# Low weight parts cut by TensorE and ScalarE, powers summed by a transfer, new orders

## The chip, the cores and the metric

One core of a Trainium2 chip runs the whole program. The metric is the device time of one execution in microseconds; the kernel before takes 1121.36 us (median of three runs, 1120.89 to 1123.05). One more execution was taken by the hardware profiler and took 1120.52 us, with a span of 1118.6 us from its first to its last instruction.

## The reference

Three parts follow one another: a linear attention with a complex decay, one token after the other, and two feed-forward layers over the 3072 tokens.

```python
# attention, B=4, H=8, S=768, D=48
for t in range(S):
    ar, ai = (a_re_n[:, :, t, :, None], a_im_n[:, :, t, :, None])
    new_re = ar * S_re - ai * S_im
    new_im = ar * S_im + ai * S_re
    kv = np.einsum('bhd,bhe->bhde', k[:, :, t], v[:, :, t])
    S_re, S_im = (new_re + kv, new_im)
    y[:, :, t] = np.einsum('bhd,bhde->bhe', q[:, :, t], S_re)
# first layer: 384 -> 2048 -> 384
h = x @ w_in
g = np.where(h >= 1, h, np.where(h <= -1, 0.0, (h + 1) ** 2 / 4))
x = g @ w_out
# second layer: 384 -> 1536 -> 384, after a division by the root mean square
xn = x / rms * rms_g
g = xn @ w_gate
out = (g / (1 + exp(-g)) * (xn @ w_val)) @ w_out2
```

`a_re_n` and `a_im_n` are the decay scaled to a magnitude of at most 0.999.

## The kernel before

**Tiling.** The attention and the first layer run as one stage over 8 halves of a sequence (384 tokens each, `h` or `half` in the code), each of three chunks of 128 tokens. For every half VectorE (DVE) makes the running products of the decay: it scales the decay (`dve_scale`, `dve_normalise`), multiplies along blocks of 16 tokens (`dve_block`), over the blocks (`dve_totals`, `dve_level`) and applies the result (`dve_apply`), which gives the powers of the decay. Queries are multiplied by them (`dve_q`) and keys by their inverse (`dve_kk`, `dve_k`); both go to DRAM and come back turned. The inverse needs the sum of the squares of real and imaginary part of the powers: ScalarE (ACT) squares (`act_power`, into two tiles), DVE adds (`dve_power`), ACT takes the reciprocal by logarithm and exponential (`act_power_inverse`), DVE refines it (`dve_invert`). With the turned keys and queries TensorE (PE) does each chunk's attention in tile `f_turn`: `pe_kt` turns the keys, `pe_a` the scores, which DVE masks (`dve_mask`), `pe_y` the result, `pe_st` the state that the next chunk adds to its own. The result goes through ACT (`act_y`), DRAM and back into the one tile `f_xf`, and ACT and DVE cut it into two parts, `f_x_hi` and `f_x_lo`.

**Two parts.** The layers' products are exact enough only as three single-pass products of such parts: high by high, low by high, high by low (`moe_up`, `moe_down`). So each weight is also cut. The 16 pieces of `w_in` (8) and `w_out` (8), 128 x 768 each, go through a ring of three slots, `f_stage`: SP loads a piece once the low part of the piece three before is made, ACT copies the high part (L104), DVE subtracts (L111) and signals `w_cut`. The first layer multiplies a half's 16 column groups (`pe_up` into three banks, `pe_down` into three accumulators), 9 products of 384 columns each. The first `pe_up` of the stage needs the first piece's low part and `x_lo` of all three chunks of half 0; the later ones of that half need their own pieces. Between them ACT (`act_up`, `act_g_hi`) and DVE (`dve_g`, `dve_g_lo`) make the activation.

**Order.** Every engine works off a list that is written out: SP_ORDER, PE_ORDER, DVE_ORDER and ACT_ORDER (L204 to L413). An entry names a function, its chunk or range and, last, its half; "up", "d0", "d12", "g", "lo", "hi" and ACT's "up" go through the layer's 128 column groups in turn. Each engine waits in its own order, by semaphores. GpSimd (POOL) issues, from half 1 on, one transfer that adds the squares of the decay into `f_wrk` (`pool_sum_squares`). PE_ORDER holds 70 products of 128 columns under "warm" (`pe_warm`, L962) between the attention pieces of half 0; nothing reads their result.

**After it.** The second stage (names with `s_`) works 512 tokens at a time and is bound by PE; the change does not touch it but for the place of its first pieces ("next", "up_cut") in the lists.

## Time and profile before

| | |
|---|---|
| median of three runs | 1121.36 us |
| profiled execution | 1120.52 us, span 1118.6 us |
| first product of the first layer | 122.62 us after the start |
| busy: PE, DVE, ACT, POOL | 1012.4, 680.3, 516.7, 41.5 us |
| mean granted clock of PE | 0.987 of 2.4 GHz |

Times in the rows are microseconds from the start of the span unless marked ns. A group of instructions is shown by its line, engine and operation, the tile written, an arrow and the tiles read. "Idle before" is what the engine stood still ahead of the instruction and what ended it. Busy time is no proof of a bound: it counts a wait inside a full queue as nothing, and which wait ends last has to be read in each stretch.

### The profile page before, as it was taken

How to read it: one execution, taken by the hardware profiler on the slowest of the kernel's cores; microseconds unless marked ns; L12 is line 12 of the kernel's file. 1: busy time of each engine (PE TensorE's matmuls, PEld its weight loads, DVE VectorE, ACT ScalarE, POOL GpSimd, SP SyncE). 2: the span in 40 equal slices, each digit the busy share in tenths (PEclk: the TensorE clock that was granted, in tenths of full speed). 3: DMA queues.
4: the chain of work that ended last, by engine and by line, in shares of the span. 5: the costliest groups of instructions: out<-in, count | busy, mean ns of one | idle time of the engine just before them, and what ended most of it. 6: DMA issues, size and time to landing. Idle time of an engine off the chain costs nothing.

```text
span 1118.6 us, 15456 instructions
## 1 busy us (share of the span) xinstructions
PE 1012.4 (91%) x5972; PEld 912.3 (82%) x5972; DVE 680.3 (61%) x1291; ACT 516.7 (46%) x831; POOL 41.5 (4%) x41
## 2 busy tenths in 40 slices
PE   0067599999999999999999999999999999999997
PEld 0066498999899998999999988888888888888886
DVE  5989989999899989994333653423324224233221
ACT  5524476585757566564445753323233223232211
POOL 0000000000000000000000116000000000000000
PEclk9998699999999999999999999999999999999999
DMA  4574562717555364544212522010010100000000
GB/s 170 151 214 135 169 192 80 238 44 216 145 151 174 116 189 122 149 126 125 88 43 71 163 92 72 1 57 1 1 57 0 42 14 0 29 1 1 29 1 30
DMA packets 78440, 103.38 MB, mean 92 GB/s; under 512 B 4898, under 2 KB 60962, under 8 KB 77474
## 3 DMA queue, kind: packets, MB, share of 16 engines
q1 hardware_dynamic: 70226, 81.81, 24.0%
q10 hardware_dynamic: 7136, 16.52, 4.4%
q0 software_dynamic: 1008, 4.13, 2.1%
q8 instruction: 43, 0.70, 0.3%
q14 instruction: 27, 0.22, 0.1%
HBM read 65.28 MB, written 33.03 MB: 88 GB/s over the span
## 4 chain that ended last, share of the span: by engine, by line
PE 58%; DVE 3%; ACT 2%; DMA 2%; issue 1%; POOL 0%; ACTq 0%; DVEq 0%
PE s_val L1481 13%; PE s_gate L1481 13%; PE s_acc L1462 13%; PE f_acc L454 7%; PE f_up L445 7%; PE f_turn L995 1%; DMA f_up_stage<-w_val 1%; DMA f_big<-aP 1%; PE f_turn L1026 1%; PE f_turn L1013 1%; PE f_turn L1009 1%; PE s_sum L1403 0%; DMA f_wrk<-f_wrk 0%; ACT f_ramp L680 0%; PE f_turn L979 0%
## 5 line engine op out<-in xcount | busy, mean ns | idle before, releaser
L1433 DVE TENSOR_TENSOR s_silu<-s_silu,s_val 128x512 f32<-128x512 f32 x72 | 49.4, 686 | 234.2 <-PE s_val L1481 234.2
L445 PE MATMUL f_up<-f_x_hi,f_wi_hi 128*128 128x384 f32 x384 | 131.5, 342 | 18.6 <-DVE f_x_lo L905 18.6
L454 PE MATMUL f_acc<-f_g_hi,f_wo_hi 128*128 128x384 f32 x384 | 135.6, 353 | 9.2 <-DVE f_g_lo L915 9.1
L445 PE MATMUL f_up<-f_x_hi,f_wi_lo 128*128 128x384 f32 x384 | 129.3, 337 | 0.0
L445 PE MATMUL f_up<-f_x_lo,f_wi_hi 128*128 128x384 f32 x384 | 129.2, 336 | 0.0
L454 PE MATMUL f_acc<-f_g_hi,f_wo_lo 128*128 128x384 f32 x384 | 129.1, 336 | 0.0
L454 PE MATMUL f_acc<-f_g_lo,f_wo_hi 128*128 128x384 f32 x384 | 128.9, 336 | 0.0
L680 ACT ACTIVATE f_ramp<-f_up,f_consts 128x384 f32<-128x384 f32 x128 | 73.6, 575 | 99.0 <-PE f_up L445 95.3
L1411 ACT ACTIVATE s_g_hi<-s_silu 128x512 fp32r<-128x512 f32 x72 | 45.5, 632 | 158.9 <-DVE s_silu L1433 158.9
L910 DVE SCALAR_TENSOR_TENSOR f_ramp<-f_ramp,f_up 128x384 f32<-128x384 f32 x128 | 70.0, 548 | 66.1 <-ACT f_ramp L683 66.0
L1409 ACT ACTIVATE s_silu<-s_gate 128x512 f32<-128x512 f32 x72 | 43.0, 597 | 131.5 <-PE s_gate L1481 131.4
L687 ACT ACTIVATE f_g_hi<-f_ramp 128x384 fp32r<-128x384 f32 x128 | 66.3, 521 | 76.8 <-DVE f_ramp L910 71.8
L445 PEld LDWEIGHTS f_up<-f_x_hi,f_wi_hi 128*128 128x128 f32 x384 | 72.7, 189 | 19.3 <-issue 18.2
L1462 PE MATMUL s_acc<-s_g_hi,s_wd_hi 128*128 128x512 f32 x216 | 86.1, 399 | 0.0
L1481 PE MATMUL s_gate<-s_x_lo,s_wg_hi 128*128 128x512 f32 x216 | 85.1, 394 | 0.0
L1481 PE MATMUL s_val<-s_x_lo,s_wv_hi 128*128 128x512 f32 x216 | 85.1, 394 | 0.0
L1481 PE MATMUL s_gate<-s_x_hi,s_wg_hi 128*128 128x512 f32 x216 | 84.6, 392 | 0.0
L1481 PE MATMUL s_val<-s_x_hi,s_wv_hi 128*128 128x512 f32 x216 | 84.6, 392 | 0.0
L454 PEld LDWEIGHTS f_acc<-f_g_hi,f_wo_hi 128*128 128x128 f32 x384 | 72.3, 188 | 14.9 <-DVE f_g_lo L915 13.0
L1462 PE MATMUL s_acc<-s_g_lo,s_wd_hi 128*128 128x512 f32 x216 | 84.1, 389 | 0.0
L1462 PE MATMUL s_acc<-s_g_hi,s_wd_lo 128*128 128x512 f32 x216 | 84.1, 389 | 0.0
L1481 PE MATMUL s_val<-s_x_hi,s_wv_lo 128*128 128x512 f32 x216 | 83.9, 389 | 0.0
(131 smaller groups left out, 2051.8 us busy)
## 6 DMA issues: line engine op xcount, KB each, us to landing
qd<-f_qpk SPq DMA_DIRECT2D x24, 384.0 KB, 3.3
kd<-f_kpk SPq DMA_DIRECT2D x24, 384.0 KB, 4.2
f_qT<-qd SPq DMA_DIRECT2D x23, 384.0 KB, 3.9
f_kT<-kd SPq DMA_DIRECT2D x23, 384.0 KB, 3.4
f_big<-aP ACTq DMA_DIRECT2D x6, 1152.0 KB, 8.8
f_kk<-kP SPq DMA_DIRECT2D x8, 576.0 KB, 6.1
f_qraw<-qP SPq DMA_DIRECT2D x24, 192.0 KB, 3.3
f_v<-vP SPq DMA_DIRECT2D x24, 192.0 KB, 4.8
```

The lines of the kernel that those rows point to most:

```text
L445: last = nc.tensor.matmul(dst, w[:, i, k, :], xs[:, k, :], start=(k == 0 and w is wi[0] and xs is x[0]), stop=(k == KT - 1 and w is wi[1]))
L454: last = nc.tensor.matmul(acc[k][:, :], w[:, i, k * P:(k + 1) * P], g[:, t % LAG, :], start=(i == 0 and w is wo[0] and g is g_hi), stop=(i ...
L680: nc.scalar.activation(z, up[t % UP_BANKS][:, :], ACT.Relu, bias=consts[:, 0:1], scale=0.5)\
L687: nc.scalar.activation(g_hi[:, t % LAG, :], ramp[:, t % LAG, :], ACT.Copy).then_inc(g_hi_done, 1)
L910: nc.vector.scalar_tensor_tensor(out=ramp[:, t % LAG, :], in0=ramp[:, t % LAG, :], scalar=1.0, in1=up[t % UP_BANKS][:, :], op0=ALU.min, op ...
L995: last = nc.tensor.matmul(turn[half][:, g * CH:(g + 1) * CH], keys(n)[:, head, :], queries(n)[:, head, :], start=True, stop=True)
L1009: nc.tensor.matmul(turn[0][64 * b:64 * b + D, g * CH:(g + 1) * CH], state[:, head * D:(head + 1) * D], queries(n)[:, head, :], start=True, ...
L1409: nc.scalar.activation(silu[:, i % LAG, :], ps_gate[i % 2][:, :], ACT.Silu).then_inc(silu_done, 1)
L1411: nc.scalar.activation(g_hi[:, i % LAG, :], silu[:, i % LAG, :], ACT.Copy).then_inc(g_hi_done, 1)
L1433: nc.vector.tensor_tensor(silu[:, i % LAG, :], silu[:, i % LAG, :], ps_val[i % 2][:, :], ALU.mult)\
L1462: mm = nc.tensor.matmul(acc[k][:, :], w[:, i, k * P:(k + 1) * P], x[:, i % LAG, :], start=(i == 0 and w is wd_hi and x is g_hi), stop=(i = ...
L1481: last = nc.tensor.matmul(ps[i % 2][:, :], w[:, k, cols], x[par][:, k, :], start=(k == 0 and w is hi and x is x_hi), stop=(k == KT - 1 and ...
```

## The change

Three things are done otherwise, and all four lists are written anew.

- **Low parts of the weights.** PE makes them in the six banks of the layer: for each half of a piece (384 columns) a product of the piece with the identity (`f_ident`, full precision, several passes) and one of its high part with the negative identity (`f_minus`, new, made once by DVE), added in the bank (`pe_cut`). ACT copies the two halves out (`act_cut_lo`) and signals `w_cut`. DVE's 16 subtractions go. As the banks are those of the layer, the first `pe_up` now waits for all 16 pieces.
- **Squares of the powers.** From half 1 on POOL issues a transfer that adds one square into the other (`pool_sum_powers`), and DVE's addition goes; `act_power_inverse` waits for that transfer. Half 0 stays with DVE.
- **Unread products.** `pe_warm` goes.

The core of the diff, without the four lists of which a few lines stand here:

```diff
@@ -204,214 +204,217 @@
 PE_ORDER = [
-    ("warm", 24, 2, 0), ("kt", 0, 0), ("a", 0, 0, 0), ("a", 0, 1, 0), ("warm", 6, 0), ("y", 0, 0), ("st", 0, 0),
...
+    ("cut", 0, 1, 0), ("cut", 1, 2, 0), ("cut", 2, 3, 0), ("cut", 3, 4, 0), ("cut", 4, 5, 0), ("cut", 5, 6, 0),
...
@@ -477,6 +480,7 @@
         consts = sb("consts", [P, 3])
+        minus = sb("minus", [P, P], F32R)
         safe = sb("safe", [P, KT + 1])
@@ -492,7 +496,7 @@
         scan_link = sem("scan_link")
-        dma_summed = sem("dma_summed")
+        dma_summed, p_dma_summed = sem("dma_summed"), sem("p_dma_summed")
         p_squared, p_summed, p_logged, p_exped = [sem(n) for n in ("p_squared", "p_summed", "p_logged", "p_exped")]
@@ -506,12 +510,37 @@
         flag_mm, flag_cp, flag_st = sem("flag_mm"), sem("flag_cp"), sem("flag_st")
-        load_w, cut_hi, cut_lo, w_cut, n_w, _ = split_weights(
+        load_w, cut_hi, _, w_cut, n_w, _, w_hi_done = split_weights(
             nc, ctx, "f", moe_parts(w_in, w_out, wi, wo), stage, 3, 2 * GT)
-        load_up, cut_up_hi, cut_up_lo, up_cut, n_up, _ = split_weights(
+        load_up, cut_up_hi, cut_up_lo, up_cut, n_up, *_ = split_weights(
             nc, ctx, "u", [(w_gate, flat(up_w[0]), flat(up_w[1])), (w_val, flat(up_w[2]), flat(up_w[3]))],
             up_stage, 3, 2 * GT)
         assert n_up <= NF1
+        cut_banks = acc + up
+        cut_mm = sem("cut_mm")
+        def halves(n):
+            parts = []
+            for src, hi, lo in moe_parts(w_in, w_out, wi, wo):
+                parts += [(hi[:, c:c + GT], lo[:, c:c + GT]) for c in range(0, src.shape[1], GT)]
+            return [(stage[:, n % 3, j * GT:(j + 1) * GT], *parts[2 * n + j], cut_banks[2 * (n % 3) + j])
+                    for j in range(2)]
+        def pe_cut(pe, first, end):
+            for n in range(first, end):
+                pe.wait_ge(w_hi_done, n + 1)
+                wait(pe, w_cut, n - 2)
+                for w, hi, _, bank in halves(n):
+                    nc.tensor.matmul(bank[:, :], ident[:, :], w, start=True, stop=False)
+                    nc.tensor.matmul(bank[:, :], minus[:, :], hi, start=False, stop=True).then_inc(cut_mm, 1)
+        def act_cut_lo(act, first, end):
+            for n in range(first, end):
+                act.wait_ge(cut_mm, 2 * n + 2)
+                for _, _, lo, bank in halves(n):
+                    last = nc.scalar.activation(lo, bank[:, :], ACT.Copy)
+                last.then_inc(w_cut, 1)
         def chunk(h, c):
@@ -642,7 +671,10 @@
             lanes = chunk_lanes(y1_flat, first, end)
-            act.wait_ge(p_summed, NCH * h + end)
+            if h == 0:
+                act.wait_ge(p_summed, end)
+            else:
+                act.wait_ge(p_dma_summed, 16 * h)
             nc.scalar.activation(lanes, chunk_lanes(big[:, NIM, :], first, end), ACT.Ln).then_inc(p_logged, end - first)
@@ -701,6 +733,8 @@
                 cut_hi(act, *rest)
+            elif what == "w_lo":
+                act_cut_lo(act, *rest)
             elif what == "set":
@@ -734,6 +768,10 @@
             pool.dma_start(wrk[:, 0, :], wrk[:, 1, :], accum_op=ALU.add).then_inc(dma_summed, 16)
+        def pool_sum_powers(pool, h):
+            pool.wait_ge(p_squared, 2 * NCH * (h + 1))
+            pool.dma_start(big[:, NIM, :], y1_flat, accum_op=ALU.add).then_inc(p_dma_summed, 16)
         def dve_mul_add(dve, at, m, factor, three, out):
@@ -831,13 +869,15 @@
         def dve_power(dve, h, first, end):
-            dve.wait_ge(p_squared, 2 * (NCH * h + end))
-            lanes = chunk_lanes(big[:, NIM, :], first, end)
-            nc.vector.tensor_tensor(lanes, lanes, chunk_lanes(y1_flat, first, end), ALU.add)\
-              .then_inc(p_summed, end - first)
+            if h == 0:
+                dve.wait_ge(p_squared, 2 * end)
+                lanes = chunk_lanes(big[:, NIM, :], first, end)
+                nc.vector.tensor_tensor(lanes, lanes, chunk_lanes(y1_flat, first, end), ALU.add)\
+                  .then_inc(p_summed, end - first)
             if h % 2 == 1 and end == NCH:
                 last = big[:, NIM, SLOT - LANES + NB - 1::NB]
-                dve.wait_ge(p_summed, NCH * (h + 1))
+                dve.wait_ge(p_dma_summed, 16 * h)
                 for i, (op, bound) in enumerate(((ALU.is_ge, SAFE_POWER), (ALU.is_le, 2.0))):
                     wait(dve, safe_done, 2 * (h // 2) + i)
@@ -916,9 +956,7 @@
         def dve_piece(dve, half, what, *rest):
-            if what == "w_lo":
-                cut_lo(nc.vector, dve, *rest)
-            elif what in ("q", "k", "mask", "xlo", "state"):
+            if what in ("q", "k", "mask", "xlo", "state"):
                 c, *rest = rest
@@ -959,12 +997,6 @@
-        def pe_warm(pe, n, from_k=0):
-            wait(pe, k_done, from_k)
-            for _ in range(n):
-                nc.tensor.matmul(up[0][:, 0:P], ident[:, :], ident[:, :], start=True, stop=True)
         def pe_kt(pe, n):
@@ -1030,8 +1062,8 @@
             s, i = t // NF1, t % NF1
-            if s == 0:
-                pe.wait_ge(w_cut, i // 2 + 1)
+            if t == 0:
+                pe.wait_ge(w_cut, n_w)
             if i == 0:
@@ -1041,8 +1073,6 @@
                 pe.wait_ge(g_lo_done, t + 1)
-                if s == 0:
-                    pe.wait_ge(w_cut, n_w // 2 + i // 2 + 1)
             if i == 0:
@@ -1055,8 +1085,8 @@
         def pe_piece(pe, half, what, *rest):
-            if what == "warm":
-                pe_warm(pe, *rest)
+            if what == "cut":
+                pe_cut(pe, *rest)
             else:
@@ -1112,8 +1142,11 @@
                                     pattern=[[1, BLK], [BLK, CB]], channel_multiplier=-1).then_inc(masks_done, 1)
-            for h in range(1, STEPS):
-                pool_sum_squares(pool, h)
+            for h in range(1, STEPS + 1):
+                if h < STEPS:
+                    pool_sum_squares(pool, h)
+                if h > 1:
+                    pool_sum_powers(pool, h - 1)
             second["gpsimd"](pool)
@@ -1135,7 +1168,8 @@
             nc.vector.tensor_copy(mask[:, :], turn[0][:, 0:P]).then_inc(mask_done, 1)
-            dve.wait_ge(mask_done, 1)
+            nc.vector.tensor_scalar(minus[:, :], ident[:, :], -1.0, None, ALU.mult).then_inc(mask_done, 1)
+            dve.wait_ge(mask_done, 2)
             dve_run(dve)
@@ -1143,7 +1177,7 @@
             nc.tensor.matmul(turn[0][:, 0:P], at[:, 0, :], at[:, 1, :], start=True, stop=True).then_inc(mask_mm, 1)
-            pe.wait_ge(mask_done, 1)
+            pe.wait_ge(mask_done, 2)
             pe_run(pe)
```

PE, ahead of the first product of the layer (`f_up<-f_x_hi,f_wi_hi` at L445, now L477). Before, from the result of chunk 2 (the last of half 0) to the first layer product:

```order
L1013 MATMUL f_turn<-f_at,f_v 48x128 x2
L1026 MATMUL f_turn<-f_v,f_ktok 96x48 x8
L966 MATMUL f_up<-f_ident 128x128 x10
L445 MATMUL f_up<-f_x_hi,f_wi_hi 128x384
L445 MATMUL f_up<-f_x_lo,f_wi_hi 128x384
```

Now, from the scores of chunk 0 to those of chunk 1 (`f_spare` holds chunk 1's keys and queries):

```order
L1027 MATMUL f_turn<-f_qT,f_kT 128x128 x8
L535 MATMUL f_acc<-f_stage,f_ident 128x384
L536 MATMUL f_acc<-f_wo_hi,f_minus 128x384
L535 MATMUL f_acc<-f_stage,f_ident 128x384
L536 MATMUL f_acc<-f_wo_hi,f_minus 128x384
L1045 MATMUL f_turn<-f_at,f_v 48x128 x8
L1058 MATMUL f_turn<-f_v,f_ktok 96x48 x8
```

The products of the identity alone are gone, and pieces of weights stand between the attention's steps: nine ahead of chunk 0's turned keys, the rest singly after that, the last two ahead of the first layer product.

ACT, around its first instruction of the layer (`f_ramp<-f_up`). Before:

```order
L640 ACTIVATE f_y_sb<-f_big 128x48x8
L646 ACTIVATE f_y_sb<-f_big 128x1152
L648 ACTIVATE f_y_sb<-f_y_sb 128x1152
L675 ACTIVATE f_x_hi<-f_xf 128x3x128
L680 ACTIVATE f_ramp<-f_up,f_consts 128x384
```

Now:

```order
L669 ACTIVATE f_y_sb<-f_big 128x48x8
L542 ACTIVATE f_wo_lo<-f_up 128x384 x2
L104 ACTIVATE f_wo_hi<-f_stage 128x768
L707 ACTIVATE f_x_hi<-f_xf 128x3x128
L542 ACTIVATE f_wo_lo<-f_acc 128x384 x2
L678 ACTIVATE f_y_sb<-f_big 128x1152
L680 ACTIVATE f_y_sb<-f_y_sb 128x1152
L712 ACTIVATE f_ramp<-f_up,f_consts 128x384
```

The last weight pieces are cut here, behind the squares of half 1's powers (L669), and the reciprocal of these powers (L678, L680) comes behind chunk 2's `x_hi`.

DVE, around `x_lo` of chunk 2, which the first `pe_up` waits for. Before, from chunk 1's `x_lo` to chunk 2's:

```order
L905 TENSOR_TENSOR f_x_lo<-f_xf,f_x_hi 128x3x128
L836 TENSOR_TENSOR f_big<-f_big,f_y_sb 128x1152
L843 SCALAR_TENSOR_TENSOR f_safe<-f_big,f_safe 128x3 x2
L899 TENSOR_TENSOR f_state<-f_state,f_turn 96x384
L816 SCALAR_TENSOR_TENSOR f_big<-f_wrk 128x1152
L820 SCALAR_TENSOR_TENSOR f_wrk<-f_big,f_wrk 128x1152
L852 TENSOR_TENSOR f_big<-f_big,f_y_sb 128x1152
L855 SCALAR_TENSOR_TENSOR f_big<-f_big,f_y_sb 128x1152
L871 TENSOR_TENSOR f_qpk<-f_big,f_qraw 128x16x3x8 x2
L862 TENSOR_TENSOR f_kk<-f_kk,f_big 128x1152
L880 TENSOR_TENSOR f_kpk<-f_big,f_kk 128x16x3x8 x2
L905 TENSOR_TENSOR f_x_lo<-f_xf,f_x_hi 128x3x128
```

Now, chunk 2's and what stands around it:

```order
L911 TENSOR_TENSOR f_qpk<-f_big,f_qraw 128x16x3x8 x2
L854 SCALAR_TENSOR_TENSOR f_big<-f_wrk 128x1152
L858 SCALAR_TENSOR_TENSOR f_wrk<-f_big,f_wrk 128x1152
L862 SCALAR_TENSOR_TENSOR f_wrk<-f_wrk 128x1152
L869 TENSOR_TENSOR f_big<-f_big,f_wrk 128x2304
L945 TENSOR_TENSOR f_x_lo<-f_xf,f_x_hi 128x3x128
L883 SCALAR_TENSOR_TENSOR f_safe<-f_big,f_safe 128x3 x2
L911 TENSOR_TENSOR f_qpk<-f_big,f_qraw 128x16x3x8 x2
L892 TENSOR_TENSOR f_big<-f_big,f_y_sb 128x1152
L950 SCALAR_TENSOR_TENSOR f_ramp<-f_ramp,f_up 128x384
```

Chunk 2's `x_lo` stood behind the inverse of half 1's powers (L852, L855), its keys (L862, L880) and a third pair of queries (L871); these now come behind it, and the scaling of half 2's decay (L862, L869), part of which came behind it, now comes ahead.

## Rows read from the trace of the kernel before

**Rows 1.** The page: PE's busy share and granted clock, in tenths, 40 slices.

```profile
PE   0067599999999999999999999999999999999997
...
PEclk9998699999999999999999999999999999999999
```

**Rows 2.** Stretches, start:end: length, busy us of PE, PEld, DVE, ACT, POOL (instructions), clock, DMA.

```profile
61.41:122.62 61.21, 38.45 (x340) 36.60 (x341) 54.54 (x112) 20.43 (x26) 0.86 (x1) 0.83 0.59 170
122.62:143.00 20.38, 17.90 (x119) 16.93 (x120) 19.47 (x33) 10.76 (x19) 0.00 (x0) 0.83 0.73 209
143.00:510.00 367.00, 355.38 (x2556) 343.53 (x2555) 344.38 (x743) 236.60 (x399) 4.30 (x5) 1.00 0.51 150
510.00:664.00 154.00, 151.40 (x1005) 147.79 (x1004) 73.99 (x119) 86.47 (x158) 3.17 (x2) 1.00 0.27 85
```

**Rows 3.** Waits of PE after 122.7: us in total, times, longest.

```profile
PE f_up L445 <- DVE f_x_lo L905: 18.6, 2, 18.1
PE f_acc L454 <- DVE f_g_lo L915: 9.1, 8, 2.2
```

**Rows 4.** Waits of DVE from 17 to 122.7.

```profile
DVE f_at L886 <- PE f_turn L995: 3.4, 2, 3.1
DVE f_wi_lo L111 <- ACT f_wi_hi L104: 1.8, 1, 1.8
DVE f_state L899 <- PE f_turn L1026: 1.1, 1, 1.1
```

**Rows 5.** Timeline of DVE, 17.9 to 125: start, duration, line, tiles [idle before].

```profile
25.80 0.95 DVE L111 TENSOR_TENSOR f_wi_lo<-f_stage,f_wi_hi 128x768 fp32r<-128x768 f32 x1
26.67 0.45 DVE L741 TENSOR_TENSOR f_big<-f_big 128x288 f32<-128x288 f32 x1
...
84.02 0.69 DVE L886 TENSOR_TENSOR f_at<-f_turn,f_mask 128x512 f32<-128x512 f32 x1 [3.06 <-PE f_turn L995]
...
110.97 1.36 DVE L836 TENSOR_TENSOR f_big<-f_big,f_y_sb 128x1152 f32<-128x1152 f32 x1
...
121.92 0.55 DVE L905 TENSOR_TENSOR f_x_lo<-f_xf,f_x_hi 128x384 fp32r<-128x384 f32 x1
122.39 1.35 DVE L824 SCALAR_TENSOR_TENSOR f_wrk<-f_wrk 128x1152 f32<-128x1152 f32 x1
...
124.53 2.55 DVE L831 TENSOR_TENSOR f_big<-f_big,f_wrk 128x2304 f32<-128x2304 f32 x1
```

**Rows 6.** Timeline of PE ahead of the first layer product.

```profile
81.94 3.75 PE L995 MATMUL f_turn<-f_spare 96*128 96x128 f32 x16 [2.22 <-ACT f_ktok L656]
...
94.80 2.02 PE L995 MATMUL f_turn<-f_qT,f_kT 96*128 96x128 f32 x16 [0.17 <-ACT f_ktok L656]
...
102.08 2.46 PE L966 MATMUL f_up<-f_ident 128*128 128x128 f32 x20
122.62 0.66 PE L445 MATMUL f_up<-f_x_hi,f_wi_hi 128*128 128x384 f32 x1 [18.08 <-DVE f_x_lo L905]
```

**Rows 7.** Timeline of ACT in half 0.

```profile
71.75 1.16 ACT L633 ACTIVATE f_big<-f_big 128x1152 f32<-128x1152 f32 x1 [1.89 <-issue]
...
77.16 4.04 ACTq L600 DMA_DIRECT2D f_big<-aP  x1
...
82.06 0.84 ACT L104 ACTIVATE f_wo_hi<-f_stage 128x768 fp32r<-128x768 f32 x1
...
94.18 0.85 ACT L656 ACTIVATE f_ktok<-f_turn 128x384 f32<-128x384 f32 x2
```

**Rows 8.** Chain of waits: start, duration, an unbroken run of layer products.

```profile
474.25 3.16 PE f_acc L454 x18
```

**Rows 9.** Groups of DVE, 143 to 510: count, busy us, mean ns.

```profile
L836 DVE TENSOR_TENSOR f_big<-f_big,f_y_sb 128x1152 f32<-128x1152 f32 x6 | 8.1, 1348 | 0.0
```

**Rows 10.** DMA issues: engine, count, KB each, median us to landing.

```profile
f_wrk<-f_wrk POOLq DMA_DIRECT2D x7, 576.0 KB, 5.8
...
f_stage<-w_out SPq DMA_DIRECT2D x8, 384.0 KB, 3.6
```

159 lines of the change are left out of this document (83 added, 76 removed), and 230 rows, old and new, of tables (ACT_ORDER, DVE_ORDER, PE_ORDER, SP_ORDER).

## The prediction

> **What bounds the kernel now.** I read the page first: PE is idle for two slices, busy six to seven tenths up to slice 6, then nine or more to the end [rows 1]. Then the stretches [rows 2]: from 122.62 us, where the first layer product starts, PE is short of work only by 20.38 - 17.90 = 2.5 us up to 143, by 367.00 - 355.38 = 11.6 us up to 510 and by 2.6 us up to 664, so the kernel is PE's work laid end to end behind a start. The waits of PE name what holds the start: the first product waits 18.1 us for `x_lo` of chunk 2, and 9.1 us in eight later waits are DVE's `g_lo` [rows 3]. DVE is the engine behind both: 344.38 of 367 us busy from 143 to 510 [rows 2], and from its first weight cut to `x_lo` of chunk 2 it waits only some 6 us [rows 4, 5]. Two things can therefore shorten the time: an earlier first product, and fewer waits on DVE after it. The rest, the same products, stays.
>
> **The start, part by part.**
>
> Weight cuts off DVE. One takes 26.67 - 25.80 = 0.87 us of its queue [rows 5]. Eight stand ahead of `x_lo` of chunk 2: -7.0 us. The other eight (another 7.0 us) stood in the crowded stretch behind it.
>
> Moved work on DVE. From chunk 1's `x_lo`, just ahead of 110.97, to chunk 2's at 121.92 pass 10.95 us [rows 5]. In it stay the state (a 384-column operation, about 0.5) and two 1152-column scalings (1.28 each and 0.2 of gaps): 3.2 us. The rest, 7.7 us, goes behind or away. A third scaling (123.66 - 122.39 = 1.3, by the 1.35 of its row) and the normalising (2.55 long, 2.5 in the queue) come ahead [rows 5]: +3.8 us. Together DVE has 7.0 + 7.7 - 3.8 = 10.9 us less ahead of the first layer product; with the waits unchanged that is 111 instead of 122.
>
> New waits on DVE. The carry into half 1 now follows the normalising at once and waits for ACT's negation: 1.2 us [rows 7], which a weight cut and a mask covered. The inverse of half 0's powers comes behind weight pieces on ACT: about 1 us. The dearest is chunk 1: before, DVE waits 3.06 us for its scores [rows 5]. DVE comes there some 7 us earlier, but the scores do not: ACT's issue of half 2's decay takes 4.04 us and then ACT has piece 11 to copy (0.84) and other cuts ahead of it (a low part is two copies from PSUM, 0.85 [rows 7]), PE cuts piece 11, and only then come the scores. I put them at 82 to 85, against 85.7 before, and the wait at 4.5 to 6. Minus the 1.8 us of wait for weights that goes [rows 4], the waits grow by about 3.5 us. First product: 122.6 - 10.9 + 3.5 = 115.2. The ends are 111 (none of the new waits) and 122 (scores and copies of chunks 1 and 2 each another 3 us later).
>
> PE's new products. No row shows a cut. From both sides: 20 passes of 128 columns of the identity took 2.46 us [rows 6], 0.123 each; the piece's product has two such passes of 384 columns, 0.74 us, and the high part's is one layer product, 3.16 / 18 = 0.18 us [rows 8]. Two halves: 1.8 us a piece, 29 us for 16. At the lower of the two clocks, 1.2 GHz, twice that, 59 us. PE stands idle for two slices, 56 us [rows 1], and for 61.21 - 38.45 = 22.8 us between 61.41 and 122.62 [rows 2], plus what the 70 unread products took (140 passes, 17 us); the cuts of nine pieces come ahead of all attention. So I take them at nothing, save where one delays the scores, above. With the cover gone they would cost the 1.8 to 3.6 us of a piece each time.
>
> ACT's copies. 16 x 0.85 = 14 us [rows 7], and five high parts (4 us) that stood behind the first product now stand ahead. ACT is busy 20.4 of the 61.2 us ahead of 122.62 [rows 2], so there is room; but the wait for all 16 pieces makes the last copy a condition of the first product. It comes behind the squares of half 1's powers (which need DVE's last apply, some 8 us ahead of `x_lo` of chunk 2), one high part, one cut and one `x_hi`: 0.84 + 1.8 to 3.6 + 0.85, so at about 113, just covered by DVE. SP's queue has the loads of pieces 8 to 15 between queries, keys and results; each waits for the cut three pieces before, and chunk 0's keys now come back behind the store of chunk 2's queries, which costs them 2 us of the 7 won. That is in my 82 to 85.
>
> **Behind the start.** The 6 additions of powers of 143 to 510 leave DVE, 6 x 1.28 = 7.7 us of queue [rows 9] (the first of seven stood ahead of 122.62 and is counted above), and 7.0 us of weight cuts; 6.4 us of half 1's inverse, keys and queries come in and 3.8 us go out: about 12 us less DVE work in 387. PE can win back at most its 11.6 us [rows 2]. The 14.1 us of both stretches and the time lost at the low clock (0.17 x 20.38 = 3.5 us) are all there is. Ends: nothing, since written orders wait in new places, and 11.6. DVE's load falls from 94 to 91 in 100, which does not empty it; I take half, 6 us. From 122.62 to 143 PE no longer has a chunk's attention among its first products, and its clock is raised by the last cuts shortly before; of 2.5 + 3.5 us I take 2 (ends 0 and 4). From 510 on PE is busy to 2.6 us and the change moves only a few pieces: 0, ends -1.5 and 1.5.
>
> The transfer of the powers: 5.8 us from issue to landing for the same size [rows 10], where DVE took 1.3. In ACT's list four to seven instructions and two or three layer groups stand between squares and reciprocal, about 5 to 9 us, so most is hidden; the ends are 0 and 6 x 5.8 = 35 us if nothing lay between, and I take 0. The Trainium skill (DMA: Bandwidth & Descriptors, "Anatomy of one DMA — SWDGE (gpsimd) path") fits such a transfer as some 2.0 us and its bytes at 436 GB/s, which is an estimate of 3.4 us for these 590 KB; the row of this kernel says 5.8, and the row decides. By the page's figure the hiding would be safe everywhere, by the row it is short in one or two halves.
>
> **Sum.** 1120.5 (the profiled execution) - 7.4 - 2 - 6 - 0 = 1105.1. The median of the runs is 0.8 us above the profiled one, so I predict 1106.
>
> **The rivals.**
>
> 1. *The clock falls in half 0.* The unread products are gone. For it: after 2.22 us idle the scores of chunk 1 took 3.75 us, those of chunk 2 after 0.17 us took 2.02 [rows 6], and the clock's mean was 0.83 from 61 to 123 even with them [rows 2]. Against it: 1.8 us of cuts stand in the same gaps, and DVE, not PE, has the most work. If chunks 1 and 2 ran at 1.2 GHz, with 2 us more for scores, 1.7 for a cut and 1.5 for the result each, DVE would come 4 to 5 us later: first product at 120, time 1111. The Trainium skill (TensorE: Matmul & The Clock Gate, "HAM oscillation — how this bites in real kernels") tells this: pauses between bursts of products bring the half clock back at every burst. The two rows of scores agree in kind; by that rule removing the filler costs what this rival says.
> 2. *PE is full.* Nothing is won behind the start, since PE's small waits move instead of going: 1120.5 - 7.4 + 0.8 = 1114.
> 3. *The ring of weights becomes the start (the slower side).* All 16 pieces must be cut by ACT in its order. A piece's turn costs load 3.6 [rows 10], high part 0.84, cut 1.8 to 3.6 and copy 0.85, 7 to 9 us. If SP's queue gets the last loads out two turns late, the last copy is at 113 + 16 = 129, the first product too, and with 4 us won behind it the time is 1124. It decides from a last copy at about 126 on. Against it: pieces 12 to 15 need no more than a turn each and have 20 us.
> 4. *The transfers stall ACT.* ACT works in order, so a late sum holds `up` and `hi`. With 2 to 3 us each in six halves, and PE's three banks hiding half, 8 us come back: 1114.
>
> **Chances.** Forecast 0.62; clock 0.12; PE full 0.10; transfers 0.05; the ring 0.07; a better end (first product at 111, all 11.6 us won) 0.04, at 1096. The forecast's own range is 1100 to 1112. The whole range that holds 8 in 10, with a little of the tail on either side, is 1097 to 1119. What can be told from no change is about 0.2%, 2.2 us: faster than 1119.1 are all but the ring and parts of rivals 2 and 4: 0.87; within 0.2%: 0.05; slower: 0.08.
>
> **What would show it.** Right: the first layer product near 115 and waiting for `x_lo`; DVE's wait for chunk 1's scores longer than 3.06; PE's waits on `g_lo` down to about half; the stretch behind 510 as long as before. Wrong: the first product waiting for ACT's low parts (3), a granted clock well under 0.83 between 61 and the first product (1), waits of ACT on the powers' transfer over 2 us each (4), or PE's busy time in the stretch behind the start as full as its length with no gain in it (2).

## The result, and the profile after

The changed kernel takes 1108.77 us (median of 4 runs, 1106.13 to 1110.93) where the kernel before took 1121.39 (4 runs, 1120.89 to 1123.05). The ratio is 0.9883, with an interval of 0.9864 to 0.9902. Measured again beside some of the experiments it was 1109.31 (1107.42 to 1109.74), ratio 0.9888 [0.9873, 0.9903]. The prediction was 1106, with a range of 1097 to 1119. The profiled execution took 1106.13 us, the lowest of its four, so sums made on its trace come out 2.6 us better than the median.

Where the gain lies is read from the moments at which a half's first layer product starts. The two fences below cut each program at the same products: the first of half 0, the first of half 1, the first of half 6, and the first gate product of the second stage. Columns are as in [rows 2].

The kernel before:

```profile
122.62:195.61 72.99, 67.73 (x463) 64.61 (x464) 68.81 (x134) 46.44 (x76) 0.86 (x1) 0.95 0.53 150
195.61:541.29 345.68, 336.83 (x2434) 326.63 (x2434) 308.40 (x666) 216.94 (x373) 3.44 (x4) 1.00 0.50 147
541.29:664.17 122.88, 120.28 (x784) 117.18 (x784) 60.62 (x94) 70.45 (x127) 3.17 (x2) 1.00 0.28 86
```

The kernel after:

```profile
114.00:186.40 72.40, 68.38 (x472) 65.05 (x472) 65.82 (x138) 46.07 (x74) 1.72 (x2) 0.96 0.53 145
186.40:525.82 339.42, 335.82 (x2424) 325.98 (x2425) 301.67 (x655) 214.22 (x369) 7.76 (x9) 1.00 0.56 157
525.82:650.01 124.19, 120.92 (x782) 117.87 (x782) 60.35 (x93) 70.24 (x128) 3.15 (x2) 0.99 0.28 85
```

The layer starts 122.62 - 114.00 = 8.6 us earlier. Half 0 then takes 0.6 us less, halves 1 to 5 take 345.68 - 339.42 = 6.3 us less, and the rest takes 124.19 - 122.88 = 1.3 us more. From the gate product to the end it is 454.4 us before and 454.5 after. That is 14.1 us of span, 1118.6 to 1104.5. PE's own work in the three stretches together is the same, 524.84 and 525.12 us: nothing was won on the products. Its idle time between them fell from 16.7 us to 10.9.

PE after, the scores of chunk 0, the places of [rows 6] and the cuts of pieces 12 and 15 (start, duration, line, tiles [idle before <- releaser]):

```profile
66.59 3.75 PE L1027 MATMUL f_turn<-f_qT,f_kT 96*128 96x128 f32 x16 [1.80 <-ACT f_ktok L688]
79.15 1.95 PE L1027 MATMUL f_turn<-f_spare 96*128 96x128 f32 x16
88.41 1.53 PE L535 MATMUL f_acc<-f_stage,f_ident 128*128 128x384 f32 x2 [0.52 <-ACT f_wo_hi L104]
91.66 2.10 PE L1027 MATMUL f_turn<-f_qT,f_kT 96*128 96x128 f32 x16
108.10 1.65 PE L535 MATMUL f_acc<-f_stage,f_ident 128*128 128x384 f32 x2 [7.61 <-ACT f_wo_hi L104]
114.00 0.66 PE L448 MATMUL f_up<-f_x_hi,f_wi_hi 128*128 128x384 f32 x1 [2.33 <-DVE f_x_lo L945]
119.26 0.36 PE L448 MATMUL f_up<-f_x_lo,f_wi_hi 128*128 128x384 f32 x1
```

Chunk 1's scores stand at 79.15 and take 1.95 us; before they stood at 81.94 and took 3.75 [rows 6]. The last cut starts after 7.61 us of idle PE, at the lower clock (1.65 us for two passes, where two at the upper one take 0.81). The first layer product waits 2.33 us where it waited 18.08. The first sixteen layer products follow each other at 0.32 us, from 119.26 on soon at 0.17. The kernel before has its own cold start of the layer, of eleven products up to 126.26, but its scores of chunk 0 ran at the upper clock, 2.02 us where they now take 3.75:

```profile
69.62 2.02 PE L995 MATMUL f_turn<-f_qT,f_kT 96*128 96x128 f32 x16 [0.34 <-ACT f_ktok L656]
126.26 0.34 PE L445 MATMUL f_up<-f_x_hi,f_wi_lo 128*128 128x384 f32 x1
```

ACT after, the places of [rows 7]: decay load, squares of half 2, last copy of a low part, logarithm of half 1's powers.

```profile
75.28 0.42 ACTq L629 DMA_DIRECT2D f_big<-aP  x1
83.63 2.13 ACT L638 ACTIVATE f_wrk<-f_big 128x2304 f32<-128x2304 f32 x1 [3.41 <-issue]
111.70 0.87 ACT L542 ACTIVATE f_wo_lo<-f_acc 128x384 fp32r<-128x384 f32 x2 [3.25 <-PE f_acc L536]
113.15 1.16 ACT L678 ACTIVATE f_y_sb<-f_big 128x1152 f32<-128x1152 f32 x1 [0.57 <-DMA f_big<-f_y_sb]
```

The issue that took ACT 4.04 us before takes 0.42. The last low part is done at 112.6, ahead of `x_lo`. The logarithm waits 0.57 us for the new transfer.

DVE after, the masks of chunk 1 and chunk 2 and the end of the start (compare [rows 5]):

```profile
81.43 1.28 DVE L926 TENSOR_TENSOR f_at<-f_turn,f_mask 128x512 f32<-128x512 f32 x2
92.90 0.69 DVE L926 TENSOR_TENSOR f_at<-f_turn,f_mask 128x512 f32<-128x512 f32 x1 [2.53 <-PE f_turn L1027]
106.44 1.35 DVE L854 SCALAR_TENSOR_TENSOR f_big<-f_wrk 128x1152 f32<-128x1152 f32 x1
107.90 1.36 DVE L858 SCALAR_TENSOR_TENSOR f_wrk<-f_big,f_wrk 128x1152 f32<-128x1152 f32 x1
109.36 1.36 DVE L862 SCALAR_TENSOR_TENSOR f_wrk<-f_wrk 128x1152 f32<-128x1152 f32 x1
110.82 2.56 DVE L869 TENSOR_TENSOR f_big<-f_big,f_wrk 128x2304 f32<-128x2304 f32 x1
113.30 0.55 DVE L945 TENSOR_TENSOR f_x_lo<-f_xf,f_x_hi 128x384 fp32r<-128x384 f32 x1
```

The mask of chunk 1 has no bracket: the wait of 3.06 us is gone. A new one of 2.53 us stands at chunk 2, whose scores come behind the cut of piece 12, at the lower clock (the row at 88.41). The scaling and normalising of half 2 stand as one block of 6.9 us ahead of `x_lo`. The two largest waits of DVE from 17 to 114 (answering [rows 4]; all of them add up to 7.3 us):

```profile
DVE f_at L926 <- PE f_turn L1027: 4.0, 3, 2.5
DVE f_big L779 <- ACT f_big L662: 1.3, 1, 1.3
```

Waits of PE behind the start, 114 to 520 (answering [rows 3]; total, times, longest):

```profile
PE f_acc L457 <- DVE f_g_lo L955: 4.7, 5, 1.2
PE f_up L448 <- DVE f_x_lo L945: 3.5, 4, 2.3
```

The kernel before, 122.7 to 520:

```profile
PE f_acc L454 <- DVE f_g_lo L915: 7.1, 6, 2.2
```

And ACT, 110 to 500, on the powers' transfer:

```profile
ACT f_y_sb L678 <- DMA f_big<-f_y_sb: 3.7, 3, 1.7
```

PE's waits on `g_lo` fell from 7.1 us to 4.7 up to 520, and from the 9.1 of [rows 3] to 6.5 over the whole layer. The transfer makes ACT wait three times, 1.7 us at most.

### The profile page after: what moved, and what is told of

Its sections match the earlier page's. It is cut to its first block, busy times and chain, and to the rows that moved or that the text cites. A ratio compares the mean times of both kernels' runs of the same rounds, so it can differ in the third digit from the quotient of the medians.

```text
span 1104.5 us, 15347 instructions
## 1 busy us (share of the span) xinstructions
PE 1033.5 (94%) x5928; PEld 917.5 (83%) x5928; DVE 660.3 (60%) x1269; ACT 528.0 (48%) x863; POOL 47.6 (4%) x48
## 4 chain that ended last, share of the span: by engine, by line
PE 65%; DVE 7%; ACT 5%; DMA 3%; issue 2%; ACTq 1%; POOL 0%; SPq 0%; DVEq 0%
PE s_val L1515 13%; PE s_gate L1515 13%; PE s_acc L1496 13%; PE f_acc L457 10%; PE f_up L448 9%; PE f_turn L1027 2%; DMA yd<-f_y 1%; PE f_turn L1058 1%; PE f_turn L1045 1%; ACT f_g_hi L719 1%; PE f_turn L1041 1%; DVE f_g_lo L955 1%; ACT f_ramp L712 1%; DVE f_big L779 1%; DVE f_ramp L950 1%
## 5 line engine op out<-in xcount | busy, mean ns | idle before, releaser
L955 DVE TENSOR_TENSOR f_g_lo<-f_ramp,f_g_hi 128x384 fp32r<-128x384 f32 x128 | 71.7, 562 | 30.0 <-ACT f_g_hi L719 29.5
L1515 PE MATMUL s_gate<-s_x_hi,s_wg_lo 128*128 128x512 f32 x216 | 83.9, 388 | 0.0
```

Source lines behind the costliest of these rows:

```text
L955: nc.vector.tensor_tensor(g_lo[:, t % LAG, :], ramp[:, t % LAG, :], g_hi[:, t % LAG, :].bitcast(F32), ALU.subtract).then_inc(g_lo_done, 1)
L1515: last = nc.tensor.matmul(ps[i % 2][:, :], w[:, k, cols], x[par][:, k, :], start=(k == 0 and w is hi and x is x_hi), stop=(k == KT - 1 and ...
```

## The experiments

The question behind them: which part of the change brings what, and whether the products that cut the weights are only hidden or do something. "Marks" are the starts of a half's first layer product.

**Before, without the unread products.**

```diff
-    ("warm", 24, 2, 0), ("kt", 0, 0), ..., ("warm", 6, 0), ("y", 0, 0), ...
+    ("kt", 0, 0), ..., ("y", 0, 0), ...
```

> The kernel before without the 70 unread products, nothing else changed. Theory A (VectorE holds the start, TensorE's clock matters little there): chunk 0 and 1 scores and results at the lower clock cost at most 2 us each of the way to the first layer product, most of it beside VectorE's work; first layer product at 122 to 125 us, time within 2.5 us of before. Theory B (the filler keeps the clock): scores of every chunk take 3.7 us instead of 2.0, results and state twice as long, first layer product at 127 or later, time 4 us or more above before.

Measured: 1126.97 us against 1121.11, ratio 1.0047 [1.0031, 1.0063]. PE of this kernel; the rows to compare are those of [rows 6]:

```profile
82.10 3.75 PE L995 MATMUL f_turn<-f_spare 96*128 96x128 f32 x16 [1.47 <-ACT f_ktok L656]
94.95 3.75 PE L995 MATMUL f_turn<-f_qT,f_kT 96*128 96x128 f32 x16 [0.32 <-ACT f_ktok L656]
103.75 2.80 PE L1026 MATMUL f_turn<-f_v,f_ktok 128*96 128x48 f32 x16
125.68 0.66 PE L445 MATMUL f_up<-f_x_hi,f_wi_hi 128*128 128x384 f32 x1 [19.13 <-DVE f_x_lo L905]
```

Chunk 2's scores now take 3.75 us too (2.02 before), its state 2.80 (1.56 before). The layer starts 3.1 us later, hardly later than theory A said and earlier than theory B's 127; in the scores and in the time theory B held. The filler was worth 5.9 us in the kernel before, so taking it out was no free part of the change.

**Before, with VectorE's weight cuts made nearly free.**

```diff
-            ops.tensor_tensor(lo, stage[:, n % slots, :], hi.bitcast(F32), ALU.subtract)
+            ops.tensor_tensor(lo[:, 0:1], stage[:, n % slots, 0:1], hi[:, 0:1].bitcast(F32), ALU.subtract)
```

The other columns of the low parts are zeros, so the output isn't the reference's.

> The kernel before with VectorE's 16 weight cuts of the first layer reduced to one column each; the rest of the low parts is filled with zeros by GpSimd at the start, so the low parts of the weights are left out of the result. All lists as before. Theory A (VectorE's queue is the start): 8 x about 0.8 us = 6.4 us less queue ahead of the first layer product, some of it lost in longer waits for scores; first layer product at 117 to 119, another 1 to 3 us won behind it, time 1113 to 1117. Rival (the chunks' way through DRAM is the start): the waits of VectorE for scores take up what is won, first product at 121 or later, time above 1118.

Measured: 1119.61 us, ratio 0.9978 [0.9963, 0.9992]; the layer starts at 120.19. DVE's waits up to 122, which answer [rows 4]:

```profile
DVE f_wi_lo L112 <- ACT f_wi_hi L104: 6.2, 2, 6.0
DVE f_at L888 <- PE f_turn L997: 2.6, 2, 2.3
```

A cut now takes 0.15 us where it took 0.87, so the eight ahead of the layer should give back 5.8 us; they gave 2.4. DVE came early to piece 4 and stood 6.0 us for its high part, in a queue that works in order. The start lies between the two theories; the time is above 1118, as the rival said, but what ate the gain was mainly this wait for a high part and not the waits for scores. Making a step cheap is not the same as taking it out of the queue: the change takes the waits for high parts away from DVE too.

**After, with the cuts narrowed on both engines.**

```diff
-                    nc.tensor.matmul(bank[:, :], ident[:, :], w, start=True, stop=False)
+                    nc.tensor.matmul(bank[:, 0:32], ident[:, :], w[:, 0:32], start=True, stop=False)
...
-                    last = nc.scalar.activation(lo, bank[:, :], ACT.Copy)
+                    last = nc.scalar.activation(lo[:, 0:32], bank[:, 0:32], ACT.Copy)
...
+                nc.gpsimd.memset(rest, 0.0).then_inc(filled, 1)
```

> The changed kernel with its weight cuts on TensorE and ScalarE reduced from 384 to 32 columns; the rest of the low parts is zeros from GpSimd, so they are left out of the result. It prices the new cuts. Theory A (they are covered but for the scores of chunk 1 and the last piece): first layer product at 112 to 114, time 0 to 2 us under the changed kernel's 1108.8. Rival (the new cuts cost on the way): first layer product under 110, time 4 us or more under it.

Measured: 1113.46 us, ratio 0.9939 [0.9916, 0.9962], about 4.5 us slower than the changed kernel. Two things are mixed in it, and the first is of the experiment's own making. GpSimd's fills, and DVE's first operation beside them:

```profile
2.49 4.79 POOL L1149 MEMSET f_wi_lo<- 128x5632 f32 x1
7.22 4.79 POOL L1149 MEMSET f_wo_lo<- 128x5632 f32 x1
```

```profile
3.72 8.37 DVE L1176 TENSOR_SCALAR f_minus<-f_ident 128x128 fp32r<-128x128 f32 x1
```

A negation of 128 columns took 8.37 us, to the end of the second fill, and everything behind it on DVE came 3.9 us later (the first scaling at 18.16 instead of 14.28). That agrees with the Trainium skill (SBUF — State Buffer, "Who interferes with whom"), by which VectorE and GpSimd can lock each other out of one port pair for a whole instruction. The second thing: chunk 1's scores took 3.76 us instead of 1.95. This run can't price it, so the next but one repeats it without the fills.

**After, with the powers added by VectorE again.**

```diff
-                    pool_sum_powers(pool, h - 1)
...
-            if h == 0:
-                dve.wait_ge(p_squared, 2 * end)
+            dve.wait_ge(p_squared, 2 * (NCH * h + end))
```

> The changed kernel with the squares of the powers added by VectorE again in halves 1 to 7, each ahead of the inverse by a few entries, and without the transfers. It prices the transfer. Theory A (VectorE's 1.3 us each count, the transfer is hidden): 9 us more VectorE work in 387, first layer product 1 us later, PE's waits behind it up by 1 to 4 us, time 1109.5 to 1113. Rival (the transfer stalls ScalarE and eats its gain): no more than 1 us from the changed kernel, or faster.

Measured: 1114.31 us, ratio 0.9939 [0.992, 0.9958]: 5.0 to 5.5 us more than the changed kernel and above theory A's range. Its marks: layer at 116.63 (+2.6), half 1 at 189.95, half 6 at 537.05. Halves 1 to 5 take 347.1 us, where the change takes 339.42. In that stretch stand five additions of 1.28 us each, 6.4 us, so by the profiles DVE's queue passes on to PE at least what is taken from it. But the profiled run was near the top of its six, and the profiles differ by 9.9 us where the medians differ by 5 to 5.5, for seven additions of 9.0 us together. By the medians some six tenths come through.

**After, with only TensorE's part of the cuts narrowed.** Pieces 0 to 2 stay whole and fill the banks once.

```diff
-                    nc.tensor.matmul(bank[:, :], ident[:, :], w, start=True, stop=False)
+                    e = GT if n < 3 else 32
+                    nc.tensor.matmul(bank[:, 0:e], ident[:, :], w[:, 0:e], start=True, stop=False)
```

> The changed kernel with the identity and minus products of pieces 3 to 15 of the first stage's weights cut to 32 of their 384 columns; ScalarE still copies all 384 columns, so the rest of the low parts is what the bank held (the output isn't the reference's). It takes TensorE's part of the weight cuts away and leaves ScalarE's and the start of the kernel as they are. Theory W: those products are what keeps TensorE at 2.4 GHz between 60 and 100 us, so without them the scores of chunks 1 and 2 take 3.75 us instead of 1.95 and 2.10, the state products 2.8 instead of 1.56, VectorE waits 3 to 4 us for them, the first layer product starts at 117 to 118 instead of 114.0, and the median is 1111 to 1113. Rival F: the products are covered and do nothing else; first layer product at 114.0, 1108 to 1109. Rival C: they delay the chunks' products; without them the first layer product starts at 112 to 113, 1106 to 1107.5.

Measured: 1109.70 us (1109.47 to 1109.95), ratio 0.9896 [0.987, 0.9922]. PE, and the stretch from 60 us to the layer:

```profile
79.08 3.76 PE L1028 MATMUL f_turn<-f_spare 96*128 96x128 f32 x16
92.61 3.76 PE L1028 MATMUL f_turn<-f_qT,f_kT 96*128 96x128 f32 x16
117.04 0.66 PE L448 MATMUL f_up<-f_x_hi,f_wi_hi 128*128 128x384 f32 x1 [5.50 <-DVE f_x_lo L946]
...
60.00:90.00 30.00, 24.72 (x148) 23.36 (x149) 20.52 (x44) 12.33 (x19) 0.86 (x1) 0.50 0.88 273
```

All the rows of theory W are there: the granted clock is 0.50 from 60 to 90 us, where the change has 0.86, the scores take 3.76, and the layer starts 3.0 us later. With 12 times fewer columns in them the cuts are not cheaper but dearer for the start. But the median is within 1 us of the changed kernel's, below the 1111 to 1113 that W gave. The two profiled spans differ by 3.5 us (2.7 against the changed kernel's second profile), the medians by 0.4 to 0.9. Both profiles of the changed kernel are of its fastest execution, which is part of the gap; whether the later start costs anything in the median is not shown.

**After, with the layer begun earlier.** On DVE `x_lo` of chunk 2 stands behind the first scaling of half 2, and the first gradients between the normalising and the inverses; on ACT the last cuts stand ahead of the powers.

```diff
-    ("scale", 0, 0, 3, 2), ("scale", 1, 0, 3, 2), ("scale", 2, 0, 3, 2), ("normalise", 0, 3, 2), ("xlo", 2, 0),
+    ("scale", 0, 0, 3, 2), ("xlo", 2, 0), ("scale", 1, 0, 3, 2), ("scale", 2, 0, 3, 2), ("normalise", 0, 3, 2),
```

> The changed kernel with the layer begun earlier: on VectorE x_lo of chunk 2 stands right behind the first scaling of half 2, and the gradients and low parts of the first steps of half 0 stand between the normalising, the q and the inverses of half 1; on ScalarE the last weight cuts stand ahead of chunk 2's powers. Nothing is left out. Theory Q (what sets the first layer product at 114.0 is VectorE's queue: 7 us of scaling and normalising of half 2 ahead of x_lo): x_lo is done at 108 to 109, the first layer product starts at 109 to 110, the median is 1103.5 to 1105.5. Rival R (the ring of weights: the last high part is made at 107.2, its low part needs the products and the copies until 112.6): the first product starts at 109, but the layer then waits for the copies until 112.6 and the median is 1107 to 1108.5. Rival D (half 2's scaling comes later and the same microseconds are waited for later, on half 1's decays): 1108 to 1109.

Measured: 1107.48 us (1105.98 to 1108.80), ratio 0.988 [0.9853, 0.9906], which can't be told from the changed kernel. PE's largest wait and its stretch up to the first product of half 1:

```profile
PE f_acc L465 <- DVE f_g_lo L963: 7.9, 6, 2.8
...
108.80:185.50 76.70, 68.42 (x472) 64.45 (x472) 71.08 (x142) 46.39 (x74) 1.72 (x2) 0.97 0.52 142
```

The layer started at 108.77, 5.2 us earlier, and half 1 only 0.9 earlier (185.46). The 4.3 us went into half 0: its waits on `g_lo` are 7.9 us (2.9 in the change over the same products), and DVE is busy 71.08 of 76.7 us. Theory Q was right about the first product and wrong about the time. Rival R's range holds the median, but not by its reason: the last copy ends at 107.6 here, and no wait on a copy shows. By these rows what counts is DVE's work up to half 1, not where the first product stands in it.

**After, with filler put back** (this and the repeat).

```diff
+    ("warm", 12, 0, 0), ("kt", 0, 0), ...
+    ("cut", 14, 15, 0), ("warm", 30, 3, 0), ("cut", 15, 16, 0), ("warm", 10, 3, 0), "up", "up", "up", ...
```

> The changed kernel with 52 products that nothing reads put back: 12 ahead of chunk 0's transposes, 30 behind the cut of piece 14 and 10 behind that of piece 15, all in TensorE's idle stretches. Theory S (the cuts are only half a filler: the cut of piece 12 at 88.4, that of piece 15 at 108.1 and the first 15 layer products, 0.32 us apart instead of 0.17, ran at 1.2 GHz): the layer's first products run at 2.4 GHz, 15 x 0.15 = 2.3 us, and the copy of piece 15 comes 1.5 us earlier; the first layer product stays at 114.0 and the median falls by 1.5 to 2.3, to 1106.5 to 1107.5. Rival N: the layer's first steps are set by ScalarE's and VectorE's steps (up, g, low part) and not by the products; 1108 to 1109. Rival X: the products themselves push chunk 0's transposes or the last cut back; 1109 to 1111.

Measured: 1104.72 us (1103.44 to 1107.87), ratio 0.9847 [0.982, 0.9874].

> The changed kernel with 52 unread products put back into TensorE's idle stretches ahead of the layer (12 ahead of chunk 0's transposes, 30 behind the cut of piece 14, 10 behind that of piece 15), once more, beside the changed kernel on the same chip. Theory S (the layer's first products and the last cut at 2.4 GHz instead of 1.2 GHz are worth what their rows show, 2 to 3 us): 2 to 4 us below the changed kernel, the interval apart from it. Rival N (the 1104.7 of the first measurement was chance, a late landing of the decays costs as much): within 1.5 us of it.

Measured: 1104.95 us (1100.54 to 1106.60), ratio 0.9835 [0.9814, 0.9857]. Beside it, on the same chip, the changed kernel:

> The changed kernel as it is, once more, beside the others of this call on the same chip: the reference for them. All theories: 1107 to 1110, with a spread of some 4 us between single runs, which goes with the time at which the decays of half 2 land (the squares of half 2 started at 83.6 us in its first profile, at 85.4 in that of the kernel with the filler).

Measured: 1109.31 us, ratio 0.9888 [0.9873, 0.9903]. The intervals don't touch: the filler takes off 4.4 us, and this kernel beats both. PE of the changed kernel in this measurement (last cut, first product up, first product down, half 1):

```profile
108.53 1.65 PE L535 MATMUL f_acc<-f_stage,f_ident 128*128 128x384 f32 x2 [7.62 <-ACT f_wo_hi L104]
114.43 0.66 PE L448 MATMUL f_up<-f_x_hi,f_wi_hi 128*128 128x384 f32 x1 [2.33 <-DVE f_x_lo L945]
122.66 0.45 PE L457 MATMUL f_acc<-f_g_hi,f_wo_hi 128*128 128x384 f32 x1 [0.70 <-DVE f_g_lo L955]
187.10 0.44 PE L448 MATMUL f_up<-f_x_hi,f_wi_hi 128*128 128x384 f32 x1 [0.18 <-DVE f_x_lo L945]
```

And with the filler:

```profile
107.92 0.91 PE L538 MATMUL f_acc<-f_stage,f_ident 128*128 128x384 f32 x2 [0.48 <-ACT f_wo_hi L104]
114.47 0.41 PE L451 MATMUL f_up<-f_x_hi,f_wi_hi 128*128 128x384 f32 x1 [2.42 <-DVE f_x_lo L948]
120.32 0.44 PE L460 MATMUL f_acc<-f_g_hi,f_wo_hi 128*128 128x384 f32 x1 [0.90 <-DVE f_g_lo L958]
184.01 0.45 PE L451 MATMUL f_up<-f_x_hi,f_wi_hi 128*128 128x384 f32 x1
```

The layer starts at the same moment, so no gain of the 12 products ahead of chunk 0 shows up to there: chunk 0's scores still took 3.46 us (3.75 without), chunk 2's 3.26 (2.40 without). But the layer's products run at the upper clock from the first one on (the second starts 0.25 us behind it, where it was 0.45), the first product down comes 2.3 us earlier, and half 1 3.1 us earlier. That is theory S's mechanism, with 2.3 us at the first product down; the medians differ by more, 4.0 us in the first measurement and 4.4 in this one, and the rest is not traced. The cuts fill PE's gaps only as far as there are cuts, and the last one stands 7.6 us behind its neighbour. The Trainium skill (TensorE: Matmul & The Clock Gate, "HAM oscillation — how this bites in real kernels") describes such a fall of the clock between bursts; the rows at 108.53 and 107.92 show it, 1.65 against 0.91 us for the same two passes.

The first of the two measurements has a profile of its slowest execution (1107.87 us). There ACT waits 5.47 us for the decays of half 2 (2.68 in the second), copies chunk 1's `y` at 87.83 (84.41), and the layer starts at 117.11 (114.47).

**After, with each cut's products issued twice.**

```diff
                     nc.tensor.matmul(bank[:, :], ident[:, :], w, start=True, stop=False)
+                    nc.tensor.matmul(bank[:, :], minus[:, :], hi, start=False, stop=True)
+                    nc.tensor.matmul(bank[:, :], ident[:, :], w, start=True, stop=False)
```

> The changed kernel with each weight cut's products issued twice into the same bank (the result is the same): 16 pieces x 1.6 to 3.2 us more on TensorE. Theory V (the cuts of pieces 0 to 14 lie in TensorE's idle time, that of piece 15 does not: it starts at 108.1 behind the high part made at 107.2, and ScalarE's last copy ends at 112.6): pieces 0 to 14 cost nothing, piece 15 moves ScalarE's last copy to 114 to 116 and with it the first steps of the layer by 1 to 2; median 1109.5 to 1111. Rival F: nothing at all, 1108 to 1109. Rival C: all of them push the chunks' products back, 5 us and more; 1113 to 1116.

Measured: 1116.24 us (1112.69 to 1119.82), ratio 0.9953 [0.9932, 0.9974]; the layer starts at 123.36. Rival C comes nearest: the chunks' products are pushed back by more than 5 us, and its range of 1113 to 1116 ends 0.2 us below the median. Theory V (pieces 0 to 14 free) fell at pieces 6 to 8. They are cut right ahead of chunk 0's transposes, now from 57.7 to 70.3, and chunk 0's scores start at 72.94 instead of 66.59, 6.4 us later. In the changed kernel PE waits 3.1 us for chunk 0's keys after these cuts, so they were covered by about that and no more. The rest of the 9.4 us comes behind that, up to the last cut, for whose copy the first product now waits (1.0 us).

**After with filler, squares of half 2 later on ScalarE.**

```diff
-    ("squares", 0, 3, 2), ("xhi", 0, 0), ("y", 1, 0),
+    ("xhi", 0, 0), ("y", 1, 0), ("squares", 0, 3, 2),
```

> The kernel with the filler, and the squares of half 2 on ScalarE moved behind x_hi and the copy of y of chunks 0 and 1, so that a late landing of the decays of half 2 (waits of 3.1 to 5.5 us in the traces) no longer holds them. Theory A (that wait is on the path: chunk 2's transposes wait for the copy of y of chunk 1): that copy at 84.5 instead of 86 to 88, chunk 2's scores and x_lo earlier by 1.5, median 1.5 to 3 below the kernel with the filler. Rival O (VectorE's queue is full from 93 on and sets the start by itself): within 1 us of it. Rival T (the sum of the squares lands later by the move, ScalarE's root then holds x_hi of chunk 1 and y of chunk 2): 1 to 3 us slower.

Measured: 1104.95 us (1103.05 to 1105.49), ratio 0.9842 [0.9829, 0.9856]: the same as without the move. By the median theory O held: the wait for the decays, which the rows name, was not what sets the typical time. That does not clear it for single executions. The slow profile above has the late landing and a start 2.6 us later together, and the five runs here lie within 2.4 us where those of the kernel with filler lie within 6.1. With five runs each that is a hint and no proof.

**Before, with the powers' transfer alone.** On ACT the logarithm and the exponential also stand one place later in each half.

```diff
+                if h > 1:
+                    pool_sum_powers(pool, h - 1)
...
-            dve.wait_ge(p_squared, 2 * (NCH * h + end))
+            if h == 0:
+                dve.wait_ge(p_squared, 2 * end)
```

> The kernel before, and of the change only this: the sums of the squares of the powers of halves 1 to 7 by a transfer on GpSimd's queue in place of VectorE's addition, with the logarithm and the exponential one place later on ScalarE. Theory P (VectorE's time through a half is what the layer waits for, so 7 x 1.35 = 9.4 us less of it come back for the most part): 5 to 8 us below before, 1113 to 1116. Rival H (the order of before leaves 2 to 4 steps between the squares and the logarithm, and the transfer takes longer than those: ScalarE stands up to 3 us in each half, and high parts and products behind it): 1118 to 1123; the gain then needs the new order of the change. The changed kernel without the transfer lost 5.5 us.

Measured: 1140.02 us (1138.06 to 1140.54), ratio 1.0156 [1.0142, 1.017]: 18 us slower than before, far outside both theories. Rival H's wait is there, ACT standing 8.1 us in three waits for the transfer (130 to 520), but the greater part is one that no theory named, on DVE. Waits of DVE from 130 to 520:

```profile
DVE f_ramp L921 <- ACT f_ramp L689: 12.5, 11, 4.1
DVE f_safe L854 <- DMA f_big<-f_y_sb: 10.6, 3, 5.7
DVE f_big L863 <- ACT f_y_sb L654: 8.4, 2, 4.2
```

The whole view adds up to 41 us where the kernel before has 21 (its largest there is also `f_ramp`, 13.6). DVE's clamp and inverse stood where the sum had been ready at once, and now wait for the transfer with gradients and low parts behind them. The same transfer that costs 18 us in the old order brings 5 in the new one: the order is what makes it pay.

## Why the prediction was right, and where it was not

*The start, -7.4 predicted, -8.6 found.* The queue of DVE was the reason, as said: the first product still waits for `x_lo`, and where `x_lo` was moved ahead it started 5.2 us earlier. The copies end at 112.6, just covered, where 113 was put. Inside the sum one term was mis-sized. The new waits on DVE were taken at +3.5 us; in the trace its waits up to the layer are 7.3 us against 6.3 [rows 4], so +1.0. The term was high by its own parts too: 1.2 + 1 + 1.4 to 2.9 - 1.8 is 1.8 to 3.3.

The step that failed is chunk 1. Its scores were to end at 82 to 85 and DVE to wait 4.5 to 6 us for them; they ended at 81.1, and DVE did not wait. Three reasons show. ACT's issue of the decay load took 0.42 us and not the 4.04 that was carried over from [rows 7]; in all nine other profiles of the changed kernel and its variants it was 0.42 or 0.43, in the three built on the kernel before 3.1 to 3.7. The scores took 1.95 us instead of 3.75, since piece 11's cut stands right ahead of them; with the cuts narrowed they took 3.76. And DVE's new list has chunk 1's mask behind twelve blocks of half 1, where it stood behind seven: five blocks of 0.83 us each, 4.2 us of work that the prediction left out of this step. The longest wait for scores came at chunk 2 instead, 2.5 us, where the prediction had none.

Of the 1.3 us that this leaves the other way (122.6 - 10.9 + 1.0 is 112.7, found 114.0), 0.3 is in the three scalings: side by side each starts 1.46 us behind the one before, 4.4 us in all, where the sum had 4.1. The rest was not traced. The largest term, the 7.7 us of DVE's work moved behind `x_lo`, has no run of its own: its size is read from the lists and rows.

*The cuts on PE "cost nothing".* Right for the time, too simple as a reason. Doubling them cost 7.5 us, so the cover was about 3 us at pieces 6 to 8 and none at piece 15. Narrowing them brought nothing: they also keep PE's clock up for chunks 1 and 2. Their sizes were right, 1.6 us a piece at the upper clock and 3.3 to 3.6 at the lower, where 1.8 and 3.6 were worked out.

*The clock (rival 1).* The forecast gave it 0.12, at chunks 1 and 2. There it did not happen: chunk 1 ran at the upper clock where before it had not, and chunk 2's scores took 2.10 us for 2.02. But chunk 0's scores fell to the lower one (3.75 us for 2.02), and so did a place that the prediction did not price, between the cut of piece 14, which ends near 100.5, and the first layer product. The sum said "its clock is raised by the last cuts shortly before"; the last cut ran cold itself, and so did the first sixteen layer products, where it had been eleven. So the 2 us won from 122.62 to 143 did not come: the whole of half 0 gave 0.6. The sign that was named for this rival, the mean clock from 61 to the first product, reads 0.83 as before and shows none of it. The runs with filler put the price at 4.0 and 4.4 us.

*Halves 1 to 5, -6 predicted, -6.3 found.* The 6 was half of the 11.6 us that PE idled from 143 to 510. From mark to mark its idle time fell from 8.9 us to 3.6, and its busy time by 1.0. The sign named for it came only in part: PE's waits on `g_lo` were to fall to about half, and fell by a third (7.1 to 4.7 up to 520). DVE's waits on ACT's high parts grew meanwhile, from 5.4 us to 14.2 from 130 to 520. How much of DVE's relief reaches PE stays open between the six tenths of the medians and all of it in the profiles of the run without the transfer, so that taking half landed so near is in part luck.

*The transfer hidden (rival 4 at 0.05).* Right: 3.7 us in three waits. It landed in 5.0 us by the median row, below the 5.8 taken from [rows 10]. The prediction's estimate of 3.4 us from the Trainium skill (DMA: Bandwidth & Descriptors, "Anatomy of one DMA — SWDGE (gpsimd) path") was too low, and the measurement decides. What the prediction did not see is how much hung on the order: the old one would have cost 18 us.

*Behind the layer's last halves, 0 predicted, +1.3 found,* within the end of 1.5. Rivals 2 and 3 did not come: PE's idle time went, it did not move, and the first product did not wait for a copy.

Summed: -8.6 - 0.6 - 6.3 + 1.3 = -14.2 against -15.4. The median lay 2.6 us above the profile, where 0.8 had been added. So the errors partly cancel: the start gave 1.2 us more than its term, the stretch up to half 1 gave 1.4 less, halves 1 to 5 0.3 more, the end 1.3 less.

## What to carry to other kernels

Work given to a waiting engine may pay twice if it also keeps that engine's clock up. Look then for the longest gap that it leaves, and fill that one: here 52 products that nothing reads, 40 of them there, were worth 4.0 to 4.4 us. When a transfer replaces an operation, move its readers in the same edit, or the engine freed of the operation stands in its place. And an earlier first product is worth only what the engine that feeds it can keep up: 5.2 us earlier brought 0.9 at the next half.
